# Plain fp32 products in place of three fp32r products of split operands, in a feed-forward and a gated last stage

**Profiler page.** One profiled execution on the slowest core, in us unless ns is written; L12 is line 12 of the kernel. 1 busy time (PEld: TensorE's weight loads), 2 busy tenths in 40 slices (PEclk: granted clock), 3 DMA queues, 4 the chain that ended last, 5 costly groups with the idle time before them and its releaser, 6 DMA issues.

```text
span 513.0 us, 9448 instructions
## 1 busy us (share of the span) xinstructions
PE 501.4 (98%) x3682; PEld 414.3 (81%) x3682; DVE 182.4 (36%) x477; ACT 131.5 (26%) x354; POOL 241.9 (47%) x234
## 2 busy tenths in 40 slices
PE   7799999999999999999999999999999999999997
PEld 5687787788888888888888888888888888888885
DVE  6787783131221313313133131320444243432223
ACT  5888793100101100011100101021312132212220
POOL 4146783191027000199400929971999489950000
PEclk9999999999999999999999999999999999999999
DMA  7888772022003100034400000000000200020002
GB/s 272 273 264 260 275 254 100 1 82 82 0 1 105 58 0 0 1 86 160 163 0 0 1 1 0 0 0 1 0 0 1 82 0 0 0 82 0 0 0 82
DMA packets 15343, 34.48 MB, mean 67 GB/s; under 512 B 1488, under 2 KB 1872, under 8 KB 15312
## 3 DMA queue, kind: packets, MB, share of 16 engines
q1 hardware_dynamic: 14448, 32.22, 18.7%
q10 hardware_dynamic: 864, 1.84, 1.0%
HBM read 30.91 MB, written 3.15 MB: 66 GB/s over the span
## 4 chain that ended last, share of the span: by engine, by line
PE 95%; issue 1%; DMA 1%; DVE 1%; ACT 1%; POOL 0%; ACTq 0%; POOLq 0%
PE psum L615 26%; PE psum L603 25%; PE psum L668 13%; PE psum L659 13%; PE psum L683 6%; PE psum L446 3%; PE psum L484 3%; PE psum L460 2%; PE psum L492 1%; PE psum L476 1%; PE psum L499 1%; DMA k_in<-in_k 1%; PE psum L507 1%; POOL dist L1096 0%; ACT probs L714 0%
## 5 line engine op out<-in xcount | busy, mean ns | idle before, releaser
L1017 DVE SCALAR_TENSOR_TENSOR HL<-psum,HH 128x512 fp32r<-128x512 f32 x48 | 33.2, 692 | 172.4 <-ACT HH L803 172.4
L803 ACT ACTIVATE HH<-psum 128x512 fp32r<-128x512 f32 x48 | 28.8, 599 | 229.5 <-PE psum L603 229.5
L615 PE MATMUL psum<-HH,w2h 128*128 128x512 f32 x192 | 75.1, 391 | 0.0
L603 PE MATMUL psum<-UH,w1h 128*128 (+1 forms) x192 | 74.8, 390 | 0.0
L615 PE MATMUL psum<-HH,w2l 128*128 128x512 f32 x192 | 74.7, 389 | 0.0
L615 PE MATMUL psum<-HL,w2h 128*128 128x512 f32 x192 | 74.7, 389 | 0.0
L603 PE MATMUL psum<-UL,w1h 128*128 (+1 forms) x192 | 74.7, 389 | 0.0
L603 PE MATMUL psum<-UH,w1l 128*128 (+1 forms) x192 | 74.7, 389 | 0.0
L1144 POOL TENSOR_SCALAR w1h<-raw 128x2048 fp32r<-128x2048 f32 x4 | 7.7, 1928 | 118.2 <-PE psum L615 118.2
L1055 DVE TENSOR_TENSOR k_square<-k_relu 128x512 f32<-128x512 f32 x24 | 23.9, 997 | 66.6 <-ACT k_relu L828 66.5
L714 ACT ACTIVATE probs<-probs,neg_max 128x192 f32<-128x192 f32 x96 | 42.5, 444 | 10.6 <-DVE neg_max L909 9.4
(11 more groups left out here) (121 smaller groups left out, 859.2 us busy)
## 6 DMA issues: line engine op xcount, KB each, us to landing
v_in<-in_v SPq DMA_DIRECT2D x16, 384.0 KB, 4.7
raw<-in_moe_w_ch SPq DMA_DIRECT2D x6, 1024.0 KB, 5.0
v_rest<-in_v_rest SPq DMA_DIRECT2D x8, 384.0 KB, 3.9
k_in<-in_k SPq DMA_DIRECT2D x6, 512.0 KB, 5.5
out<-result SPq DMA_DIRECT2D x12, 256.0 KB, 2.1
q_in<-in_q SPq DMA_DIRECT2D x6, 384.0 KB, 3.9
raw<-in_moe_w_ch SPq DMA_DIRECT2D x8, 256.0 KB, 4.4
raw<-in_moe_w_v SPq DMA_DIRECT2D x2, 1024.0 KB, 5.2
```

Source lines behind the costliest of these rows:

```text
L603: mm = pe.matmul(bank[4 + f % 2][:, 0:BLK], w[:, kt, f * P:(f + 1) * P], x[:, kt, ds(blk * BLK, BLK)], start=kt == 0 and n == 0, stop=kt = ...
L615: mm = pe.matmul(bank[d][:, 0:BLK], w[:, f, d * P:(d + 1) * P], x[:, f % 2, :], start=f == 0 and n == 0, stop=f == FQ - 1 and n == 2)
L803: act.activation(HH[:, f % 2, :], bank[4 + f % 2][:, 0:BLK], ACT.Relu).then_inc(hid_high, 1)
L1017: dve.scalar_tensor_tensor(out=HL[:, f % 2, :], in0=bank[4 + f % 2][:, 0:BLK], scalar=0.0, in1=HH[:, f % 2, :].bitcast(F32), op0=ALU.max, ...
```

**Timings so far.**

- time, median of 3 runs: 517.18 us (516.2 to 521.05)
- profiled execution, span: 513.0 us
- TensorE matmul busy: 501.4 us (98%), 3682 instructions
- TensorE weight load busy: 414.3 us (81%)
- VectorE busy: 182.4 us (36%)
- ScalarE busy: 131.5 us (26%)
- GpSimd busy: 241.9 us (47%)
- chain that ended last: TensorE 95% of the span
- of it L615 and L603 (feed-forward): 26% and 25%
- of it L668, L659, L683 (last stage): 13%, 13%, 6%
- DMA: 34.48 MB, mean 67 GB/s

**Computes.**

```python
def _attn_ref(q, k, v, n_global, n_local):
    ...
    a = np.exp(scores)                      # banded softmax attention, 2 x 8 heads, 768 tokens, head size 64
    a = a / (np.sum(a, axis=-1, keepdims=True) + 1e-09)
    return np.matmul(a, v).astype(np.float32)

def _moe_ref(x, U, V, w_ch1, w_ch2):        # w_ch1 512x2048, w_ch2 2048x512, all float32
    xt = x.transpose(0, 2, 1)
    h = xt @ U @ V
    u = x + h.transpose(0, 2, 1)
    ch = np.maximum(u @ w_ch1, 0.0) @ w_ch2
    return (u + ch).astype(np.float32)

def _moe2_ref(x, mu_k, mu_r, w_k, w_v, w_r):   # w_k 512x1024, w_v 1024x512, w_r 512x512
    x_prev = np.concatenate([np.zeros((B, 1, D), dtype=np.float32), x[:, :-1, :]], axis=1)
    xk = mu_k * x + (1.0 - mu_k) * x_prev
    xr = mu_r * x + (1.0 - mu_r) * x_prev
    k = np.maximum(xk @ w_k, 0.0)
    v = k * k @ w_v
    r = 1.0 / (1.0 + np.exp(-(xr @ w_r)))
    return (r * v).astype(np.float32)

# reference: x = _attn_ref(...) as (2, 768, 512); x = _moe_ref(x, ...); return _moe2_ref(x, ...)
```

**Change tried.** In the feed-forward stage and in the last stage each product is now one matmul with both operands in plain fp32, and no operand is split: the tiles of high and low halves, the GpSimd, ScalarE and VectorE instructions that made them, and the semaphores between them are gone. The whole of w_ch1 and w_ch2 (as W1 and W2) stays on chip; the blocks of tokens are outermost and all 16 tiles of the hidden width are accumulated in PSUM before VectorE adds them, once for each block, so that Y = sum + UT. The mix writes u to UT and no longer to Y. The gate's input XR has room for all blocks. Loops that ran on the device are unrolled in the program. The attention's own code is unchanged, but for the loading and splitting of weights beside it.

```diff
-        slot0 = [fixed(n + "_0", [P, 4, QF], F32R) for n in wq_names]
...
-        slot1 = [region(n + "_1", [P, 4, QF], F32R) for n in wq_names]
...
+
+        region = fixed
+        W1 = region("W1", [P, KT, FT * P])
+        W2 = region("W2", [P, FT, DM])
+        UT = region("UT", [P, KT, TOK])
+        hid = region("hid", [P, 2, BLK])
+
+
+        after_at = region.at
+        region = Region(after_at)
+        XR = region("XR", [P, KT, TOK])
+        here = region("here", [P, BLK])
+        ahead = region("ahead", [P, BLK])
+        k_relu = region("k_relu", [P, 2, BLK])
+        k_square = region("k_square", [P, 2, BLK])
+        gate = region("gate", [P, TPB, DM])
+        b_at = region.at
+        WK = region("WK", [P, KT, FT2 * P])
+        WV = region("WV", [P, FT2, DM])
+        WR = region("WR", [P, KT, DM])
+        result = region("result", [P, TPB, DM])
+        c_at = region.at
+        Y = region("Y", [P, KT, TOK + 1])
+        end = region.at
...
-            for c in range(2, NCH):
-                sp.wait_ge(split_w, c - 1)
-                load_chunk(c)
+            for q in range(1, NQ):
+                sp.dma_start(quarter_of(W1, q), quarter_from(W1, q)).then_inc(w1_in[q], 16)
+                sp.dma_start(quarter_of(W2, q), quarter_from(W2, q)).then_inc(w2_in[q], 16)
+            sp.wait_ge(mix_done, 2 * PAIRS)
+            sp.dma_start(WR[:, :, :], rows(w_r, slice(0, DM))).then_inc(wr_in, 16)
+            for half in range(2):
+                cols, t = slice(half * QF, (half + 1) * QF), slice(half * FT2 // 2, (half + 1) * FT2 // 2)
+                sp.dma_start(WK[:, :, cols], rows(w_k, cols)).then_inc(wk_in[half], 16)
+                sp.dma_start(WV[:, t, :], w_v.rearrange("(t p) n -> p t n", p=P)[:, t, :]).then_inc(wv_in[half], 16)
...
-            def hidden(Q, blk, f, w1h, w1l):
-                g = FQ * (NBLK * Q + blk) + f
-                pe.wait_ge(hid_low, g + 1)
+            def hidden(blk, f):
+                if blk == 0 and f % FQ == 0:
+                    pe.wait_ge(w1_in[f // FQ], 64 if f == 0 else 16)
+                if FT * blk + f >= 2:
+                    pe.wait_ge(hid_set, FT * blk + f - 1)
                 for kt in range(KT):
-                    for n, (w, x) in enumerate(((w1h, UH), (w1l, UH), (w1h, UL))):
-                        mm = pe.matmul(bank[4 + f % 2][:, 0:BLK], w[:, kt, f * P:(f + 1) * P],
-                                       x[:, kt, ds(blk * BLK, BLK)],
-                                       start=kt == 0 and n == 0, stop=kt == KT - 1 and n == 2)
+                    mm = pe.matmul(bank[4 + f % 2][:, 0:BLK], W1[:, kt, f * P:(f + 1) * P],
+                                   UT[:, kt, blk * BLK:(blk + 1) * BLK], start=kt == 0, stop=kt == KT - 1)
                 mm.then_inc(hid_done, 1)
 
-            def project(Q, blk, f, w2h, w2l):
-                step = NBLK * Q + blk
-                pe.wait_ge(hid_low, FQ * step + f + 3)
+            def project(blk, f):
+                if blk == 0 and f % FQ == 0:
+                    pe.wait_ge(w2_in[f // FQ], 64 if f == 0 else 16)
+                pe.wait_ge(hid_set, FT * blk + f + 1)
                 for d in range(KT):
-                    if f == 0:
-                        pe.wait_ge(acc_added, KT * step + d + 1)
-                    for n, (w, x) in enumerate(((w2h, HH), (w2l, HH), (w2h, HL))):
-                        mm = pe.matmul(bank[d][:, 0:BLK], w[:, f, d * P:(d + 1) * P], x[:, f % 2, :],
-                                       start=f == 0 and n == 0, stop=f == FQ - 1 and n == 2)
-                    if f == FQ - 1:
+                    if f == 0 and blk > 0:
+                        pe.wait_ge(acc_added, KT * (blk - 1) + d + 1)
+                    mm = pe.matmul(bank[d][:, 0:BLK], W2[:, f, d * P:(d + 1) * P], hid[:, f % 2, :],
+                                   start=f == 0, stop=f == FT - 1)
+                    if f == FT - 1:
                         mm.then_inc(acc_done, 1)
-                if f < FQ - 1:
-                    mm.then_inc(hid_used, 1)
 
...
-            pe.wait_ge(u_ready, 2 * PAIRS)
-
-            for Q in range(NQ):
-                w1h, w1l, w2h, w2l = (slot0, slot1)[Q % 2]
-                pe.wait_ge(split_w, 2 * Q + 2)
-                with pe.Fori(1 if Q == 0 else 0, NBLK) as blk:
-                    hidden(Q, blk, 0, w1h, w1l)
-                    for f in range(1, FQ):
-                        hidden(Q, blk, f, w1h, w1l)
-                        project(Q, blk, f - 1, w2h, w2l)
-                    project(Q, blk, FQ - 1, w2h, w2l)
-
-
-            pe.sem_inc(sq_used, 1)
-            pe.sem_inc(value_done, TPB)
-            pe.wait_ge(split_w, NCH)
+            project(0, 2)
+            for f in range(4, FT):
+                hidden(0, f)
+                project(0, f - 1)
+            project(0, FT - 1)
+            pe.wait_ge(y_kept, 2 * PAIRS)
+            for blk in range(1, NBLK):
+                hidden(blk, 0)
+                for f in range(1, FT):
+                    hidden(blk, f)
+                    project(blk, f - 1)
+                project(blk, FT - 1)
 
             def keys(j, f):
-                pe.wait_ge(relu_done, FT2 * j + f + 1)
-                wh, wl = wk_parts[f // 4]
+                if j == 0 and f % FQ == 0:
+                    pe.wait_ge(wk_in[f // FQ], 16)
+                if FT2 * j + f >= 2:
+                    pe.wait_ge(relu_done, FT2 * j + f - 1)
                 for kt in range(KT):
-                    for n, (w, x) in enumerate(((wh, UH), (wl, UH), (wh, UL))):
-                        mm = pe.matmul(bank[6 + f % 2][:, 0:BLK], w[:, kt, (f % 4) * P:(f % 4 + 1) * P],
-                                       x[:, kt, ds(j * BLK, BLK)], start=kt == 0 and n == 0,
-                                       stop=kt == KT - 1 and n == 2)
+                    mm = pe.matmul(bank[6 + f % 2][:, 0:BLK], WK[:, kt, f * P:(f + 1) * P],
+                                   UT[:, kt, j * BLK:(j + 1) * BLK], start=kt == 0, stop=kt == KT - 1)
                 mm.then_inc(key_done, 1)
 
             def values(j, f):
-                pe.wait_ge(sq_low, FT2 * j + f + 1)
+                if j == 0 and f % FQ == 0:
+                    pe.wait_ge(wv_in[f // FQ], 16)
+                pe.wait_ge(square_done, FT2 * j + f + 1)
                 for t in range(TPB):
-                    for n, (x, w) in enumerate(((HH, WVH), (HH, WVL), (HL, WVH))):
-                        mm = pe.matmul(bank[t][:, :], x[:, f % 2, t * P:(t + 1) * P], w[:, f, :],
-                                       start=f == 0 and n == 0, stop=f == FT2 - 1 and n == 2)
+                    mm = pe.matmul(bank[t][:, :], k_square[:, f % 2, t * P:(t + 1) * P], WV[:, f, :],
+                                   start=f == 0, stop=f == FT2 - 1)
                     if f == FT2 - 1:
                         mm.then_inc(value_done, 1)
                 if f < FT2 - 1:
                     mm.then_inc(sq_used, 1)
 
-            with pe.Fori(0, NBLK) as j:
+            pe.wait_ge(wr_in, 16)
+            for j in range(NBLK):
                 pe.wait_ge(xr_done, j + 1)
-                pe.wait_ge(gate_set, TPB * j + TPB)
                 for t in range(TPB):
-                    if t >= 2:
-                        pe.wait_ge(gate_set, TPB * j + TPB + t - 1)
+                    if TPB * j + t >= 2:
+                        pe.wait_ge(gate_set, TPB * j + t - 1)
                     for kt in range(KT):
-                        for n, (x, w) in enumerate(((XRH, WRH), (XRH, WRL), (XRL, WRH))):
-                            mm = pe.matmul(bank[GATE_BANKS[t % 2]][:, :], x[:, kt, t * P:(t + 1) * P], w[:, kt, :],
-                                           start=kt == 0 and n == 0, stop=kt == KT - 1 and n == 2)
+                        mm = pe.matmul(bank[GATE_BANKS[t % 2]][:, :], XR[:, kt, j * BLK + t * P:j * BLK + (t + 1) * P],
+                                       WR[:, kt, :], start=kt == 0, stop=kt == KT - 1)
                     mm.then_inc(gate_done, 1)
                 pe.wait_ge(xk_done, j + 1)
                 keys(j, 0)
@@ -689,18 +642,13 @@
                 for f in range(2, FT2):
                     keys(j, f)
                     if f == 2:
-                        pe.wait_ge(acc_added, KT * (NQ * NBLK + 1))
-                        pe.wait_ge(result_done, TPB * j + TPB)
+                        if j == 0:
+                            pe.wait_ge(acc_added, KT * NBLK)
+                        else:
+                            pe.wait_ge(result_done, TPB * j)
                     values(j, f - 2)
                 values(j, FT2 - 2)
                 values(j, FT2 - 1)
-
...
-                    act.wait_ge(square_done, g + 1)
-                    slot_free(act, j, f)
-                    act.activation(HH[:, f % 2, :], k_square[:, f % 2, :], ACT.Copy).then_inc(sq_high, 1)
...
-            def relu(step, f):
-                act.wait_ge(hid_done, FQ * step + f + 1)
-                if f == 1:
```

(135 more changed lines are left out.)

131 lines of the change are left out of this document (24 added, 107 removed).

**Outcome.** Slower: a run takes 21.5% more time than it did.

| | before | after |
|---|---|---|
| time, median | 516.69 us (514.49 to 521.05, 4 runs) | 628.40 us (626.96 to 630.62, 4 runs) |
| ratio, with its 95% interval | 1 | 1.2152 (1.2077 to 1.2228) |
| span of the profiled execution | 513.0 us | 626.2 us |
| TensorE matmul busy | 501.4 us, 3682 instructions | 613.2 us, 3058 instructions |
| VectorE, ScalarE, GpSimd busy | 182.4, 131.5, 241.9 us | 95.1, 116.4, 76.6 us |

What follows compares the result with a forecast made beforehand. The prediction took TensorE's end-to-end matmuls to bound both changed stages: 624 products rise from 424 us to 549 us, so 517.2 + 125 - 4 = 638 us, with 627 to 654 us as the range.

Steps and rivals of the forecast that it cites:

- TensorE bounds both stages: Feed-forward to last store: matmuls stand end to end, four products in 2.72 us; 624 products take 424 us before the change.
- the split work hides behind it: Changed stages: splits on GpSimd, ScalarE and VectorE end no wait; taking them away gives almost nothing.
- plain fp32 streams its columns four times: Changed stages: one plain fp32 product costs two instructions of two passes each, in place of three fp32r passes.
- the rival by which a product costs only two passes of the fp32r kind: Changed stages: product 0.45 us, stages 283 us, kernel 376 us; faster by over 1% was given 0.02.
- 0.93 us as an upper bound: Changed stages: most that a 512-column plain fp32 product costs, scaled from the attention's two rounds of 0.35 us.
- The size of a product: Changed stages: 2 x (0.427 + 0.013) = 0.88 us for plain fp32; 624 products take 549 us, 125 us more.
- The failed term: Overhead in each plain fp32 instruction of the changed stages: 0.013 us, taken from an fp32r pass of 512 columns.
- The 4 us taken off: Whole kernel: allowance for 48 additions cut to 12, lighter GpSimd beside the attention and possibly smaller overhead; minus 4 us.

**Why the prediction was right, and by how much its terms were off.**

The main cause: a plain fp32 product of 128x128 by 512 columns takes TensorE 0.858 us (four in 3.43 us in the chain of the changed kernel), and the three fp32r passes that it replaces took 0.680 us (four products in 2.72 us). TensorE's matmuls stood end to end in both kernels with the clock at its upper level, so 624 products x 0.178 us = 111 us go straight to the end: the two changed stages took 427.6 us before and 538.7 us after. Measured side by side on one chip: 515.17 us before, 627.81 us after. The forecast of 638 us was about 10 us too high, and the measured 628.40 us lies only 1.4 us inside the lower end of its range, 627 us. The mechanism was right, the size of two terms was not.

- **That TensorE bounds both stages, and that the split work hides behind it** was right. A kernel that kept the old order, the device loops and all the splitting, and only multiplied plain fp32, took 628.26 us beside the changed kernel's 627.81 us, and spent the same 538.6 us in the two stages, counted by the chain. A kernel with the new order, resident weights, no splitting and three fp32r passes took 427.5 us for the two stages, and the kernel before took 427.5 us, counted alike. The changed kernel's VectorE works 87 us less and its GpSimd 165 us less, and no part of that reached the end.
- **That plain fp32 streams its columns four times** was right: an instruction of it took 429.2, 322.5 and 215.8 ns at 512, 384 and 256 columns, twice the columns at 2.4 GHz and 2.5 ns, and a product is two of them. So the rival by which a product costs only two passes of the fp32r kind (376 us for the kernel) was wrong. The attention's 64x64 products of 192 columns, by the code four at once on quarters of the array, were enough to see it: they gave 0.93 us as an upper bound for 512 columns.
- **The size of a product was taken as 0.88 us; it is 0.858 us.** The failed term is the overhead. The prediction carried the 0.013 us that an fp32r pass has beyond its columns over to each of the two instructions of a plain fp32 product. In a list of bare matmuls, an instruction of plain fp32 took 429.2 ns for 2 x 512 columns, 2.5 ns more than the columns at 2.4 GHz, and an fp32r pass 226.7 ns, 13.4 ns more. The 22 ns a product are 14 us over 624 products, so the sum has 549 us for the two stages where 624 x 0.858 us are 535 us, and 125 us more than before where 111 us were measured.
- **The 4 us taken off** for fewer additions and a lighter GpSimd were not there, and no row had shown them: the kernel that kept the additions and GpSimd's work was as fast, and the changed products started 2.15 us later in the profiled execution, not earlier (84.35 us against 82.20 us). That start says nothing of the change either, since it differs by 3.3 us between two executions of one kernel (82.30 and 85.58 us). The two errors point opposite ways, and 14 - 4 = 10 us is about what the 638 us were too high by (9.6 us). That the smaller error took some of the larger one back is luck.
- **Where the split work would count** was not part of the prediction, but bears on what "hidden" means. With one fp32r pass for each product, the old order and all splitting kept, the kernel took 344.32 us, with GpSimd at 49% of the chain. Without the splitting, with weights resident and the blocks outermost, it took 244.67 us. So the same step was worth nothing behind three passes and 100 us behind one. It is not the splitting alone: of the 120 us that GpSimd worked between 187.7 and 318.2 us in the kernel at 344.32 us, 48 us were splitting and 72 us were shifts, which the new order starts at 128.8 us in place of 187.7 us. The parts were not measured apart. With the weights' transfers moved out of the attention it took 237.56 us, in coarser arithmetic.

**What to carry to other kernels.**

Where a profile shows TensorE's matmuls end to end, count column streams: plain fp32 has four for a product, three fp32r passes of split operands have three, and no saving on engines that already hide behind TensorE pays for the fourth. Price each type from a row of its own type, since the overhead of a pass isn't the same for all (13 ns for fp32r, 2.5 ns for plain fp32 here). And free helper work is free only behind the load that hides it: when the matmuls are cut, ask which helper comes next and when its work can start, and when the weights' transfers run beside other loads, look at the DMA share of that stretch.

**What the runs showed of the hardware that was not expected.**

An fp32r pass carries 13 to 14 ns beyond its columns at 512, 384 and 256 columns (226.7, 173.8, 119.8 ns), where bf16 and plain fp32 carry 2.5 ns. A narrower stationary operand (229.9 ns with 64 columns, 231.6 ns with 32) does not remove it, nor do 64 rows (227.3 ns), accumulation (227.1 ns) or two banks in turn (226.7 ns). With 480 columns a pass took 216.7 ns, 17 ns beyond its columns and so slightly more than a fixed extra explains. What sets the extra stays open. Four fp32r passes cost more than one plain fp32 product that streams as many columns: a kernel with four took 656.74 us, and plain fp32 in the same place 625.15 us. At 128 columns both fp32r and plain fp32 stop near 111 ns an instruction, and bf16 goes on to 55.8 ns.

The Trainium skill, "TensorE: Matmul & The Clock Gate", section "Wait — 56ns, not 53.3ns?", has the fixed cost of a warm pass as about 2.5 ns. This case's rows agree for bf16 and for plain fp32, and differ for fp32r, where the measured 13 ns decide.
